# First-token hidden products in one fp32 pass pair instead of three fp32r passes

## The diff under test

- `plain(e)` for e = 0 to 7 multiplies fp32 M by fp32 probabilities, two fp32 matmuls (one for each half of the contraction) in the place of six fp32r ones. The second half's products (e = 8 to 15) are as before.
- ScalarE copies M from PSUM as fp32 into SBUF (`m_first_raw`, four copies of 128x512) and signals `m_raw`; the high parts (`m_first_round`) are made later from that copy, and the low parts (`m_first_low`, `m_first_pair`) read it in the place of PSUM.
- The high and low parts of the first 288 tokens' probabilities (`high2_half` and the subtraction after it) are gone.
- On VectorE the softmax of tokens 288 to 575 stands in front of M's low parts; these come after `low2_plain` and between the later `minus_plain`.
- TensorE does plain 0 to 5 in a row, without the five warming matmuls after plain 3; the score products of batch 1 stand before plain 6 and before plain 7.

```diff
--- before.py
+++ after.py
@@ -358,11 +358,12 @@
 
     s2_done, turn2_done, max2_done = sem("s2_done"), sem("turn2_done"), sem("max2_done")
     sub2_done, exp2_done = sem("sub2_done"), sem("exp2_done")
+    m_raw = sem("m_raw")
 
 
     turn2_first, max2_first, sub2_first = sem("turn2_first"), sem("max2_first"), sem("sub2_first")
     exp2_first, sum2_first, norm2_first = sem("exp2_first"), sem("sum2_first"), sem("norm2_first")
-    back2_first, high2_first, at_first = sem("back2_first"), sem("high2_first"), sem("at_first")
+    back2_first = sem("back2_first")
     m_first, m_first_high = sem("m_first"), sem("m_first_high")
     at_plain_high, at_plain = sem("at_plain_high"), sem("at_plain")
     dve_sum2, back2_done, at_mixed = sem("dve_sum2"), sem("back2_done"), sem("at_mixed")
@@ -921,28 +922,25 @@
             def plain(e):
 
                 u, f = divmod(e, 2 * PLAIN)
-                if u == 0:
-                    pe.wait_ge(m_first, (1, 2, 3, 3, 4, 4, 5, 5)[f])
                 if e == 2:
                     pe.wait_ge(turn2_done, 1)
                 if e >= 4:
                     pe.wait_ge(g_done, e - 3)
-                if e == 2 * PLAIN:
-                    pe.wait_ge(at_plain, 1)
                 out, x = banks[:, plain_bank(e), 0:U1], f % 2
-                m = lambda k, part: MB[:, f // 2, 2 * x + k, part, :]
-                a = lambda k, part: AT[1][:, 2 * u + k, part, :]
-                if e == 0:
-
+                if u == 0:
+
+                    pe.wait_ge(m_raw, 2 if f < PLAIN else 4)
                     for k in range(KM):
-                        pe.wait_ge(high2_first, k + 1)
-                        nc.tensor.matmul(out, m(k, 0), a(k, 0), start=(k == 0), stop=False)
-                        nc.tensor.matmul(out, m(k, 1), a(k, 0), start=False, stop=False)
-                    for k in range(KM):
-                        pe.wait_ge(at_first, k + 1)
-                        last = nc.tensor.matmul(out, m(k, 0), a(k, 1), start=False, stop=(k == KM - 1))
+                        pe.wait_ge(back2_first, k + 1)
+                        last = nc.tensor.matmul(out, MB_RAW[:, f // 2, 4 + x, k, :], AT_RAW[0][:, k, 1, :],
+                                                start=(k == 0), stop=(k == KM - 1))
                     last.then_inc(h_done, 1)
                     return
+                pe.wait_ge(m_first, (1, 2, 3, 3, 4, 4, 5, 5)[f])
+                if f == 0:
+                    pe.wait_ge(at_plain, 1)
+                m = lambda k, part: MB[:, f // 2, 2 * x + k, part, :]
+                a = lambda k, part: AT[1][:, 2 + k, part, :]
                 for k in range(KM):
                     last = product(out, m(k, 0), m(k, 1), a(k, 0), a(k, 1), k == 0, k == KM - 1)
                 last.then_inc(h_done, 1)
@@ -1241,15 +1239,12 @@
             scores2(1)
             pe.wait_ge(turn2_first, 2)
             warm(7, 5)
-            for e in range(4):
+            for e in range(6):
                 plain(e)
-            warm(5, 1)
-            plain(4)
-            plain(5)
+            scores1(1, 0)
             plain(6)
-            scores1(1, 0)
+            scores1(1, 1)
             plain(7)
-            scores1(1, 1)
             for e in range(2 * PLAIN, 3 * PLAIN):
                 plain(e)
             pe.wait_ge(s1_out, 2)
@@ -1340,11 +1335,17 @@
                 nc.scalar.copy(PR1[:, n % 2, 0:FULL * P], out).then_inc(tcopy_done, 1)
 
 
-            def m_first_round(k):
+            def m_first_raw(k):
                 act.wait_ge(m_done, k + 1)
                 for g in range(KM):
-                    nc.scalar.copy(MB[:, 2 * k:2 * k + 2, g:4:2, 0, :],
+                    nc.scalar.copy(MB_RAW[:, 2 * k:2 * k + 2, 4:6, g, :],
                                    banks[:, m_banks(k) + g, :].rearrange("p (a x f) -> p a x f", a=2, x=2)
+                                   ).then_inc(m_raw, 1)
+
+            def m_first_round(k):
+                act.wait_ge(m_raw, 2 * k + 2)
+                for g in range(KM):
+                    nc.scalar.copy(MB[:, 2 * k:2 * k + 2, g:4:2, 0, :], MB_RAW[:, 2 * k:2 * k + 2, 4:6, g, :]
                                    ).then_inc(m_first_high, 1)
 
 
@@ -1369,10 +1370,6 @@
             def exp2_half(k):
                 act.wait_ge(sub2_first, k + 1)
                 nc.scalar.activation(E2[:, 0, k, :], E2[:, 0, k, :], ACT.Exp, scale=SCALE).then_inc(exp2_first, 1)
-
-            def high2_half(k):
-                act.wait_ge(back2_first, k + 1)
-                nc.scalar.copy(AT[1][:, k, 0, :], AT_RAW[0][:, k, 1, :]).then_inc(high2_first, 1)
 
             def high2_plain():
                 act.wait_ge(back2_done, 1)
@@ -1464,12 +1461,11 @@
             exp1(1)
             copy_t1(1)
             place_packed(1)
-            m_first_round(0)
+            m_first_raw(0)
             for k in range(KM):
                 exp2_half(k)
-            for k in range(KM):
-                high2_half(k)
-            m_first_round(1)
+            m_first_raw(1)
+            m_first_round(0)
 
             def tanh_plain(e):
                 act.wait_ge(h_done, e + 1)
@@ -1521,18 +1517,20 @@
                 nc.scalar.copy(H5[:, :], banks[:, P5, 0:U1]).then_inc(p5_copied, 1)
 
             tanh_plain(0)
+            exp2(1)
             tanh_plain(1)
-            exp2(1)
             tanh_plain(2)
+            m_first_round(1)
             tanh_plain(3)
             high_w_out1(0)
             high_w_out1(1)
-            for e in range(4, 7):
-                tanh_plain(e)
+            tanh_plain(4)
+            tanh_plain(5)
             high2_plain()
+            copy_s1(1, 0)
+            tanh_plain(6)
+            copy_s1(1, 1)
             tanh_plain(7)
-            copy_s1(1, 0)
-            copy_s1(1, 1)
             high_w_out1(2)
             tanh_plain(8)
             high_w_out1(3)
@@ -1917,15 +1915,13 @@
             def m_first_low(f):
                 x = f % 2
                 dve.wait_ge(m_first_high, 2)
-                nc.vector.tensor_tensor(MB[:, f // 2, 2 * x:2 * x + 2, 1, :], banks[:, 0:KM, f * P:(f + 1) * P],
+                nc.vector.tensor_tensor(MB[:, f // 2, 2 * x:2 * x + 2, 1, :], MB_RAW[:, f // 2, 4 + x, :, :],
                                         read(MB[:, f // 2, 2 * x:2 * x + 2, 0, :]), ALU.subtract).then_inc(m_first, 1)
 
             def m_first_pair(p):
-                k = p // 2
-                blocks = lambda part: MB[:, p, 0:4, part, :].rearrange("p (x g) f -> p g x f", x=2)
-                dve.wait_ge(m_first_high, 2 * k + 2)
-                nc.vector.tensor_tensor(blocks(1), banks[:, m_banks(k):m_banks(k) + KM, p % 2 * 2 * P:(p % 2 + 1) * 2 * P]
-                                        .rearrange("p g (x f) -> p g x f", x=2), read(blocks(0)), ALU.subtract
+                blocks = lambda part: MB[:, p, 0:4, part, :].rearrange("p (x k) f -> p x k f", x=2)
+                dve.wait_ge(m_first_high, 2 * (p // 2) + 2)
+                nc.vector.tensor_tensor(blocks(1), MB_RAW[:, p, 4:6, :, :], read(blocks(0)), ALU.subtract
                                         ).then_inc(m_first, 1)
 
             def softmax2_first():
@@ -1941,7 +1937,6 @@
                 for k in range(KM):
                     dve.wait_ge(max2_first, k + 1)
                     nc.vector.tensor_tensor(rows(k), rows(k), spread(max2[0], k), ALU.subtract).then_inc(sub2_first, 1)
-                m_first_low(0)
                 for k in range(KM):
                     dve.wait_ge(exp2_first, k + 1)
                     nc.vector.tensor_reduce(half(sum2[0], k), rows(k), AX.X, ALU.add).then_inc(sum2_first, 1)
@@ -1955,11 +1950,6 @@
                 for k in range(KM):
                     dve.wait_ge(norm2_first, k + 1)
                     nc.vector.transpose(AT_RAW[0][:, k, 1, :], E2[:, 0, k, :]).then_inc(back2_first, 1)
-                for k in range(KM):
-                    dve.wait_ge(high2_first, k + 1)
-                    nc.vector.tensor_tensor(AT[1][:, k, 1, :], AT_RAW[0][:, k, 1, :], read(AT[1][:, k, 0, :]),
-                                            ALU.subtract).then_inc(at_first, 1)
-                m_first_low(1)
 
             def turn2(w):
                 dve.wait_ge(s2_done, w + 1)
@@ -2108,7 +2098,6 @@
             place_packed(0)
             softmax2_first()
             turn2(1)
-            m_first_pair(1)
 
 
             def minus_plain(e):
@@ -2138,18 +2127,23 @@
 
             max2_(1)
             sub2(1)
-            m_first_pair(2)
-            m_first_pair(3)
             minus_plain(0)
+            m_first_low(0)
+            sum2_(1)
             minus_plain(1)
-            sum2_(1)
-            minus_plain(2)
             norm2(1)
             back2(1)
+            minus_plain(2)
             minus_plain(3)
             low2_plain()
-            for e in range(4, 8):
-                minus_plain(e)
+            m_first_low(1)
+            m_first_pair(1)
+            minus_plain(4)
+            minus_plain(5)
```

(4 more changed lines are left out.)

## What the kernel has to compute

```python
def sm_attn(qq, kk, vv):
    s = scale * np.matmul(qq, kk.transpose(0, 1, 3, 2))
    a = np.exp(s - np.max(s, axis=-1, keepdims=True))
    a = a / (np.sum(a, axis=-1, keepdims=True) + 1e-09)
    return np.matmul(a, vv)
p_packed = sm_attn(p, k, v)              # 32 packed rows per head; 8 batches, 8 heads, 576 tokens, 64 wide
x = sm_attn(q, p_packed, p_packed)       # -> x: 4608 tokens x 512
h = x @ w_in;   g = h - np.tanh(h);        x = g @ w_out       # first MLP, d_ff 2048
h = x @ w_in2;  r = np.maximum(h, 0.0);    g = s * (r * r) + b
out = g @ w_out2
```

## The kernel as it stood

| | us |
|---|---|
| median of 3 runs | 1378.71 |
| lowest, highest | 1377.89, 1378.96 |
| the profiled execution, its time | 1378.6 |
| the profiled execution, its span | 1376.2 |
| PE busy | 1366.5 (99%) |
| DVE busy | 983.4 (71%) |
| ACT busy | 722.6 (53%) |

### Profiler output for the unedited kernel

One profiled execution on the slowest core, in us unless ns is written; L12 is line 12 of the kernel. 1 busy time (PEld: TensorE's weight loads), 2 busy tenths in 40 slices (PEclk: granted clock), 3 DMA queues, 4 the chain that ended last, 5 costly groups with the idle time before them and its releaser, 6 DMA issues.

```text
span 1376.2 us, 23073 instructions
## 1 busy us (share of the span) xinstructions
PE 1366.5 (99%) x8152; PEld 1123.0 (82%) x8152; DVE 983.4 (71%) x1782; ACT 722.6 (53%) x1458; POOL 145.2 (11%) x212
## 2 busy tenths in 40 slices
PE   9999999999999999999999999999999999999999
PEld 6777788787878788888899888888888888888887
DVE  6887868787887868777567457855597457945665
ACT  4776666666666666664323234732365334733354
POOL 1232224230424222000000000000000000000000
PEclk9999999999999999999999999999999999999999
DMA  9778979798987977759789757675577657665255
GB/s 370 252 284 284 312 235 328 238 318 262 287 281 250 294 230 242 240 171 344 254 302 348 266 191 247 221 230 201 193 265 236 200 196 260 214 225 196 100 187 195
DMA packets 127312, 342.29 MB, mean 249 GB/s; under 512 B 27104, under 2 KB 54880, under 8 KB 117216
## 3 DMA queue, kind: packets, MB, share of 16 engines
q1 hardware_dynamic: 127056, 340.24, 73.4%
q10 hardware_dynamic: 144, 0.59, 0.1%
HBM read 277.87 MB, written 62.91 MB: 248 GB/s over the span
## 4 chain that ended last, share of the span: by engine, by line
PE 96%; DVE 2%; issue 0%; DMA 0%; ACT 0%; DVEq 0%; SPq 0%; ACTq 0%
PE banks L390 12%; PE banks L391 12%; PE banks L392 11%; PE banks L1064 7%; PE banks L1096 7%; PE banks L1097 7%; PE banks L1062 7%; PE banks L1063 7%; PE banks L1098 7%; PE banks L1178 4%; PE banks L1180 4%; PE banks L1179 4%; PE banks L901 2%; PE banks L882 1%; PE banks L858 1%; PE banks L916 1%
## 5 line engine op out<-in xcount | busy, mean ns | idle before, releaser
L390 PE MATMUL banks<-g_high,w_out_ring 128*128 128x512 f32 x640 | 257.1, 402 | 0.0
L391 PE MATMUL banks<-g_low,w_out_ring 128*128 128x512 f32 x640 | 251.2, 393 | 0.0
L392 PE MATMUL banks<-g_high,w_out_ring 128*128 128x512 f32 x640 | 249.9, 391 | 0.0
L1062 PE MATMUL banks<-x_operands_wide,w_in_first 128*128 128x512 f32 x448 | 174.3, 389 | 0.0
L1063 PE MATMUL banks<-x_operands_wide,w_in_first 128*128 128x512 f32 x448 | 174.3, 389 | 0.0
L1064 PE MATMUL banks<-x_operands_wide,w_in_first 128*128 128x512 f32 x448 | 174.3, 389 | 0.0
L1096 PE MATMUL banks<-g_high,w_out_ring 128*128 128x512 f32 x448 | 174.3, 389 | 0.0
L1097 PE MATMUL banks<-g_low,w_out_ring 128*128 128x512 f32 x448 | 174.3, 389 | 0.0
L1098 PE MATMUL banks<-g_high,w_out_ring 128*128 128x512 f32 x448 | 174.3, 389 | 0.0
L390 PEld LDWEIGHTS banks<-g_high,w_out_ring 128*128 128x128 f32 x640 | 120.1, 188 | 32.0 <-issue 16.6
L392 PEld LDWEIGHTS banks<-g_high,w_out_ring 128*128 128x128 f32 x640 | 120.3, 188 | 27.6
(11 more groups left out here) (260 smaller groups left out, 2659.0 us busy)
## 6 DMA issues: line engine op xcount, KB each, us to landing
w_out_ring<-w_out_parts_scratch SPq DMA_DIRECT2D x128, 512.0 KB, 5.3
w_out_ring<-w_out_operands_scratch SPq DMA_DIRECT2D x128, 512.0 KB, 3.8
w_in_ring<-w_in SPq DMA_DIRECT2D x32, 1024.0 KB, 8.4
w_in_first<-w_in_operands_scratch SPq DMA_DIRECT2D x30, 1024.0 KB, 5.0
w_in_first<-w_in_operands_scratch SPq DMA_DIRECT2D x30, 768.0 KB, 4.2
qT<-q_T SPq DMA_DIRECT2D x16, 576.0 KB, 10.2
x1T_scratch<-out_store SPq DMA_DIRECT2D x9, 1024.0 KB, 7.5
v_rows<-v_rows SPq DMA_DIRECT2D x8, 1024.0 KB, 7.2
```

Source lines behind the costliest of these rows:

```text
L390: nc.tensor.matmul(out, high, rhigh, start=first, stop=False)
L391: nc.tensor.matmul(out, high, rlow, start=False, stop=False)
L392: return nc.tensor.matmul(out, low, rhigh, start=False, stop=last)
L1062: nc.tensor.matmul(out, high, xh, start=j in (0, 3) and kp == 0, stop=False, skip_group_check=True)
```

## Forecast, written ahead of the run

The prediction took the start, up to about 40 us, to be bound by VectorE; 1.3 us certain there plus about 0.5 us of closed gaps gave 1378.7 - 1.8 = 1376.9 us, range 1375.2 to 1378.6.

## Measured

The edit hardly moved the run time (+0.14%).

The change made the kernel slightly slower. Over 22 runs each, the changed kernel takes 1379.89 us (1378.41 to 1382.10) and the kernel before 1377.93 us (1376.49 to 1380.12); the ratio is 1.0014 with a 95% interval of 1.0008 to 1.0020, so 1.1 to 2.8 us are lost. In a later set of runs the same two kernels stood at 1379.23 and 1377.82 us, ratio 1.0014 (1.0005 to 1.0023). The profiled execution after has a span of 1377.9 us, against 1376.2.

What follows compares the result with a forecast made beforehand.

Steps and rivals of the forecast that it cites:

- the last plain product ending 1.8 us earlier: End of the plain products: plain 15 ends about 1.8 us earlier, 1.3 us certain on VectorE plus about 0.5 of gaps closed.
- TensorE's price: Plain 0 to 7 on TensorE: each product goes from 0.8 to about 1.0 us, eight costing 1.6 us more.
- Plain 0 starts 1.1 us earlier: First plain product: dropped subtractions, a closed gap and a low part of M moved back start it some 1.1 us earlier.
- The gain of 1.3 us "for certain" on VectorE: VectorE's queue up to plain 15: a certain gain of 1.3 us, beside about 0.5 us of gaps closed.
- a few tenths of stall: Before plain 6, 8 and 12: a few tenths of a us, behind second softmax, rounding, three low parts, then score maxima.
- The way to slower that I named: Late low parts of M and late second-probabilities split hold plain 8 to 11 over 3 us, plus TensorE's 1.6: 1381.7 us.
- The chance of 0.04 for slower by over 0.2%: Whole kernel: the probability given to a time more than 0.2% slower than before, 0.04.
- the middle class: Whole kernel: a time within 0.2% of the kernel before, given a chance of 0.74.

## Review

### Why the prediction was wrong

I had forecast 1376.9 us, 1.8 less than before, from the last plain product ending 1.8 us earlier; the changed kernel took 1379.89 us, and its second layer started 0.87 us later than before.

The main cause of the measured outcome: VectorE's three subtractions for M's low parts now lie under GpSimd's subtractions for w_out, all with their operands in SBUF, and take 1.76, 1.03 and 1.42 us instead of 0.65 to 0.68. From the start of one to the start of VectorE's next instruction they hold it 1.69 + 0.95 + 1.34 = 3.98 us, against 3 x 0.60 = 1.80 with GpSimd put behind them, 2.2 us more. That run, the same kernel but for GpSimd's start, had them at 0.68 us each and the second layer at 40.15 us, where the changed kernel has 41.24 (41.27 in a second profile) and the kernel before 40.37. So without this overlap the start is no longer behind the kernel before. It isn't further ahead because GpSimd then lay over the next such subtractions, the low parts of g. With GpSimd put behind the first two of these as well, the second layer started at 39.08 us, 2.2 us earlier than in the changed kernel and 1.3 earlier than before: that is what the change gives at the start when none of VectorE's work there lies under GpSimd, and of the 1.8 us forecast only 0.5 are then missing.

- **TensorE's price was right.** I put a plain fp32 product at 1.0 us against 0.8; six take 5.99 us. I took nothing from the gain for these 1.6 us over eight products, as if they lay off the path, and that was only half right: with half of each early product left out, 0.5 us for each, VectorE's split of the second probabilities came 1.2 us earlier and the stage ended 1.2 us earlier, by way of ScalarE's queue. This limits what can be gained. It isn't what was lost: with the five warming matmuls gone, plain 5 ends at 27.4 us, before at 28.7.
- **"Plain 0 starts 1.1 us earlier" failed.** It started at 21.37 us against 21.43, held by the seven warming matmuls ahead of it (19.71 us, 1.83 long). The probabilities were there near 20.7. With three warming matmuls it started at 20.54 us, in an execution whose probabilities came 0.8 us earlier, and the second layer's start moved with it. In the second profile of the changed kernel the probabilities came 1.4 us earlier than in the first and plain 0 at 21.40 us: they weren't what it waited for. The row of the warming stood in front of me, but I read only its rate.
- **The gain of 1.3 us "for certain" on VectorE was there only in part.** The first probabilities' two subtractions (0.83 us) are gone. But one low part of M (0.41 us), which had been done ahead of the first transposes, now stands behind them, and VectorE waits 0.60 us for the rounding of the second probabilities on ScalarE, where it had waited 0.40. With M's low parts at their own pace the score maxima behind them started at 32.82 us, 0.34 earlier than before, and at 32.59 with GpSimd later still.
- **The step that failed is "a few tenths of stall" before plain 6, 8 and 12, for three low parts.** I followed both queues through the new order with the durations that each instruction had in the old one. The low parts of M had been made from PSUM at a time when GpSimd was idle. The change did two things to them: both operands are now in SBUF, and they come after the split of the second probabilities, which is just what releases GpSimd. They held VectorE for 3.98 us instead of 1.80. TensorE's stalls were 0.67 us before plain 8 and 0.65 before plain 11, and the maxima started 1.8 us later instead of earlier. A third engine stood in no term of my sum.
- **The way to slower that I named** (late low parts, plain 8 to 11 held) was the right place with the wrong size, 3 us of hold; plain 8 and 11 were held 1.3 us in all. The chance of 0.04 for slower by over 0.2% went with that size; the measured loss, 0.14%, lies in the middle class, on the side that I hadn't expected.
- **How much is explained.** 0.87 us are lost by the start of the second layer, 0.90 in the second profile, and the experiments settle those: with GpSimd moved, they are gone. The measured loss is 1.1 to 2.8 us, so 0.2 to 1.9 us of it lie outside this stage. Two more runs point there: with three warming matmuls the second layer started level with the kernel before (40.42 us) and with GpSimd behind M's low parts ahead of it (40.15), yet the kernels took 1.0011 (1.0002 to 1.0020) and 1.0009 (1.0000 to 1.0017) of its time; with both edits together it was 1.0001 (0.9992 to 1.0010). In the first profile of the changed kernel ScalarE's roundings of w_out were 0.9 us behind the kernel before at 60 us and 1.5 us at 100 us, with two waits for w_out loads (2.7 us); in the second they were 0.9 and 0.8 us behind, with 0.9 us of such waits, and its span was 0.8 us longer than before, no more than the stage. These are single executions, though: this second one was a short one of its kernel (1378.75 us, median 1379.23), and the one profiled of the kernel before a long one (1378.6, median 1377.93). The load waits vary from run to run, from none to 2.9 us over the seven profiles of the changed kernel and its variants; the one profile of the kernel before has none. Whether the change makes them longer on average, and whether they are the rest of the loss, stays open: no run here isolates it.

The Trainium skill, SBUF — State Buffer, section "Who interferes with whom", states that a VectorE instruction with two SBUF inputs contends with a GpSimd instruction that reads SBUF, that the ports they share are an exclusive lock for which the order of issue decides who is blocked, and that a VectorE instruction with at most one SBUF input, outside the modes that use both ports, doesn't contend. The traces here agree. In this stage only subtractions with both inputs in SBUF were stretched on VectorE, M's by up to 1.1 us each, g's by 1.0 and 1.8 us for two of them, while the score maxima (one SBUF input) took 0.75 us under GpSimd in the kernel before as elsewhere. And each of M's three ended 0.55 us after the GpSimd subtraction during which it began (30.68 to 31.23, 32.37 to 32.92, 34.08 to 34.63 us). With this rule at hand, or with the one low part of g that took 1.79 us instead of 0.68 under GpSimd in the trace of the kernel before, the new place of M's low parts would have been the first thing to look at.

### What to carry to other kernels

When a change moves an operand from PSUM to SBUF or moves an instruction in time, its old duration no longer stands for it: look up what GpSimd does in the new interval, and what releases it, and look in the trace at hand for the same kind of instruction under GpSimd: its longer duration may already stand there. A helper engine released by a semaphore in the middle of a tight stage should be released where the critical engine has no work with two SBUF inputs, but not later than its own consumers allow: moved by one group of work it took the stage's loss away, moved by two it made this stage the shortest of all and the kernel 2.3 us slower than the changed one. And look at what stands in front of an instruction in its own queue before giving it an earlier start; here it was idle warming.

### What the runs showed of the hardware

- A VectorE subtraction of 128x512 elements with both inputs and the output in SBUF took 0.68 us alone and 1.03 to 1.76 us under a GpSimd subtraction of the same size; with one input from PSUM it took 0.65 to 0.68 alone. Five of these stretched subtractions (M's three; g's at 50.16 us in the kernel before and at 36.54 us with GpSimd behind M's low parts) ended 0.54 to 0.55 us after the GpSimd subtraction that was running when they began. GpSimd's own took 1.29 us alone and 1.38 to 1.74 beside M's three, so there both lose; where it lay over g's low parts, its four took 5.07 us against 5.04 in the kernel before, and VectorE alone lost.
- An fp32 matmul of 128x128 weights and 288 columns took 0.50 us in a row of twelve (24 records in 5.99 us), an fp32r one 0.13 us. One fp32 matmul in the place of three fp32r ones costs TensorE 0.1 us more, and its operands needn't be split for it.
- TensorE's granted clock was 0.999 or 1.00 over the span in all profiles and 1.00 from 20 to 42 us, also without the five warming matmuls after plain 3 and with three instead of seven before plain 0.
